# One core, gated linear attention and two MoE layers: attention tiles without warming matmuls, sigmoid tile by tile, a shorter routing chain, and the last two expert blocks in halves

**Profile.** How to read it: one execution, slowest core, us unless ns; L and a number is a source line. 1 busy time by engine, 2 the same in 40 slices (tenths; PEclk the granted TensorE clock), 3 DMA queues, 4 the chain that set the end, 5 groups by cost and what they waited for, 6 DMA issues and landing times.

```text
span 476.6 us, 9448 instructions
## 1 busy us (share of the span) xinstructions
PE 448.5 (94%) x2960; PEld 408.4 (86%) x2960; DVE 339.1 (71%) x726; ACT 226.0 (47%) x464; POOL 212.0 (44%) x222
## 2 busy tenths in 40 slices
PE   7998999889999999999999985799999999999984
PEld 2787788789999999999999972589999899998973
DVE  5698899799997667766776638866665656656560
ACT  3577655298876567657765738013222223300000
POOL 3476777321121111112111201897499985975010
PEclk9999999999999999999999998899999999999996
DMA  4965776311201000100010095345843348221000
GB/s 132 295 187 129 182 194 179 101 44 44 69 2 43 0 2 0 41 0 0 0 41 0 4 340 197 97 133 166 236 120 120 109 133 272 82 89 55 15 11 0
DMA packets 36210, 46.07 MB, mean 97 GB/s; under 512 B 15596, under 2 KB 29040, under 8 KB 36176
## 3 DMA queue, kind: packets, MB, share of 16 engines
q1 hardware_dynamic: 33396, 38.02, 27.4%
q0 software_dynamic: 1824, 5.09, 3.7%
q10 hardware_dynamic: 956, 2.51, 1.7%
HBM read 41.57 MB, written 5.08 MB: 98 GB/s over the span
## 4 chain that ended last, share of the span: by engine, by line
PE 87%; DVE 5%; ACT 2%; issue 2%; DMA 1%; POOL 1%; SPq 0%; DVEq 0%; POOLq 0%; ACTq 0%
PE ps L1268 19%; PE ps L1270 19%; PE ps L1269 19%; PE ps L1203 4%; PE ps L1147 3%; PE ps L1437 3%; PE ps L1284 2%; PE ps L1282 2%; PE ps L1211 2%; PE ps L1309 2%; PE ps L1170 2%; PE ps L1412 2%; PE ps L1410 2%; PE ps L1182 2%; PE ps L1193 1%
## 5 line engine op out<-in xcount | busy, mean ns | idle before, releaser
L549 POOL TENSOR_SCALAR u_buf<-u_buf 128x384 f32<-128x384 f32 x64 | 33.9, 530 | 149.7 <-ACT u_buf L669 149.7
L569 POOL TENSOR_TENSOR wts<-raw,wts 128x1024 fp32r<-128x1024 f32 (+2 forms) x39 | 84.4, 2206 | 7.2 <-ACT wts L741 7.1
L741 ACT ACTIVATE wts<-raw 128x1024 fp32r<-128x1024 f32 (+2 forms) x42 | 40.2, 983 | 82.3 <-DMA raw<-w 82.3
L901 DVE SCALAR_TENSOR_TENSOR n_buf<-u_buf 128x384 f32<-128x384 f32 x64 | 35.5, 555 | 37.6 <-POOL u_buf L549 37.6
L1268 PE MATMUL ps<-wts,g_hi 128*128 128x320 f32 x192 | 59.6, 310 | 2.3 <-DVE g_lo L918 2.3
L1270 PE MATMUL ps<-wts,g_lo 128*128 128x320 f32 x192 | 59.3, 309 | 0.0
L1269 PE MATMUL ps<-wts,g_hi 128*128 128x320 f32 x192 | 59.0, 307 | 0.0
L669 ACT ACTIVATE u_buf<-ps 128x384 f32<-128x384 f32 x64 | 31.4, 490 | 46.2 <-PE ps L1284 46.1
L1268 PE MATMUL ps<-wts,hT 128*128 x152 | 49.2, 324 | 2.3 <-DVE hT L1107 2.3
L1270 PE MATMUL ps<-wts,hT 128*128 x152 | 47.7, 314 | 0.0
L1269 PE MATMUL ps<-wts,hT 128*128 x152 | 47.6, 313 | 0.0
(11 more groups left out here) (223 smaller groups left out, 1153.8 us busy)
## 6 DMA issues: line engine op xcount, KB each, us to landing
raw<-w SPq DMA_DIRECT2D x14, 512.0 KB, 5.1
raw<-w SPq DMA_DIRECT2D x14, 480.0 KB, 5.0
raw<-w SPq DMA_DIRECT2D x14, 256.0 KB, 6.4
stage<-w_out SPq DMA_DIRECT2D x5, 480.0 KB
raw<-w SPq DMA_DIRECT2D x7, 320.0 KB, 7.0
stage<-w_in SPq DMA_DIRECT2D x4, 512.0 KB
kT_sb<-kT SPq DMA_DIRECT2D x24, 80.0 KB
sig_o<-o_gate ACTq DMA_DIRECT2D x3, 640.0 KB, 5.5
```

Source lines behind the costliest of these rows:

```text
L549: pool.tensor_scalar(u_buf[b][:], u_buf[b][:], E20, 0.0, ALU.min, ALU.max).then_inc(c_done, 1)
L569: pool.tensor_tensor(lo, src, hi.bitcast(F32), ALU.subtract).then_inc(raw_lo, 1)
L741: act.activation(hi, src, ACT.Copy).then_inc(raw_hi, 1)
L901: dve.scalar_tensor_tensor(out=n_buf[b][:], in0=u_buf[b][:], scalar=2.0, in1=u_buf[b][:], op0=ALU.add, op1=ALU.mult).then_inc(n_done, 1)
```

**Timings so far.**

| | before |
|---|---|
| device time, median of 3 executions | 477.6 us (476.71 to 477.64) |
| the profiled execution: own time / span | 478.7 us / 476.6 us |
| mean granted TensorE clock | 0.985 |
| TensorE busy | 448.5 us (94%) |
| VectorE / ScalarE / GpSimd busy | 339.1 / 226.0 / 212.0 us |
| chain of work that ended last, by engine | PE 87%, DVE 5%, ACT 2%, issue 2%, DMA 1%, POOL 1% |
| attention stage | from the start to about 92 us |
| Mish stage | about 92 to 280.5 us |
| routing, up to the first turned rows | 280.5 to 299.4 us |
| expert blocks | about 301 to 476.6 us |

**Computes.**

```python
for t in range(S):                                   # B=2, H=8, S=768, D=40
    m_new = np.maximum(f_gate[:, :, t] + m, i_gate[:, :, t])
    f_stab = np.exp(f_gate[:, :, t] + m - m_new)
    i_stab = np.exp(i_gate[:, :, t] - m_new)
    m = m_new
    C = f_stab * C + i_stab * np.einsum('bhd,bhe->bhde', vt, kt)
    n = f_stab * n + i_stab * kt
    h_tilde = np.einsum('bhde,bhe->bhd', C, qt)
    denom = np.maximum(np.abs(n . qt), 1.0)
    o = 1.0 / (1.0 + np.exp(-o_gate[:, :, t]))
    y[:, :, t] = o * h_tilde / denom
x = y as (1536, 320)
h = x @ w_in                                         # 320 x 2048
x = (h * np.tanh(np.log1p(np.exp(h)))) @ w_out       # 2048 x 320
e_idx = np.argmax(x @ w_gate, axis=1)                # 8 experts
gate_w = softmax(x @ w_gate)[e_idx]
eom = 1.0 / (1.0 + np.exp(-(x @ w_output_gate)))
out[token] = gate_w * eom[e_idx] * (np.maximum(x @ w1[e_idx], 0.0) @ w2[e_idx])
```

**Modification.**

- `WARM` goes from 1 to 0: the four single warming matmuls of a usual attention tile are gone; the double ones (`MORE_WARM`) at the first and last tile of a batch entry stay. One group of two at the start is gone too. Before the first gathered rows there are 18 warming matmuls where there were 10.
- The sigmoid of the output gate was one activation for four tiles, with a function table of its own. It is now made tile by tile, as exp, ln(1 + x), exp, in the table that is loaded already.
- For the first attention tile the rows are spread over the partitions by 16 small matmuls from on-chip data (`first_weights`), where they came from a row that a DMA had written (`mrow`).
- Routing: one of three VectorE steps on `at_blk` moves to ScalarE, the factor 128 moves into a constant, and two steps after the table become one.
- At the end of the Mish stage, the copies and turns of the three tiles of the last group start each by its own tile.
- The last two expert blocks: the second product of block 17 is cut in halves with the turning of block 18 between them, the copies of block 18 follow by halves, and its second product goes to another bank.

```diff
@@ -71,10 +71,10 @@
 MISH_PIECES = 2 * NKC + len(W_OUT_PIECES)
 
 
-WARM = 1
+WARM = 0
 MORE_WARM = 2
-START_WARM = (4, 1, 2, 4, 2, 8, 3)
-WARM_RANKS, WARM_ROWS, WARM_FIRST = 8, 10, 3
+START_WARM = (4, 1, 2, 4, 8, 3)
+WARM_RANKS, WARM_ROWS, WARM_FIRST = 8, 18, 3
 
 def build_program(nc, qT, kT, k_tok, v_tok, i_gate, f_gate, o_gate, w_in, w_out, w_gates, w1, w2, out):
     base = (nc.sbuf_base + 31) // 32 * 32
@@ -168,6 +168,7 @@
     x2T = small("x2T", [P, NKC * P], F32)
     last_row = small("last_row", [P, PR], F32)
     selx = small("selx", [64, TILES], F32R)
+    sel_row = small("sel_row", [NR, HEADS], F32R)
     rden = small("rden", [P, HEADS], F32)
     wg = small("wg", [P, NKC, 2 * EXPERTS], F32)
     logits = small("logits", [P, TILES, 2 * EXPERTS], F32)
...
@@ -480,7 +481,7 @@
             pool.iota(p_int[:], [[0, 1]], base=0, channel_multiplier=1).then_inc(consts, 1)
             pool.iota(iota_row[:], [[1, P]], base=0, channel_multiplier=0).then_inc(consts, 1)
             pool.iota(iota_blk[:], [[1, BLOCKS]], base=0, channel_multiplier=0).then_inc(consts, 1)
-            pool.iota(iota_tile[:], [[1, TILES]], base=0, channel_multiplier=0).then_inc(consts, 1)
+            pool.iota(iota_tile[:], [[P, TILES]], base=0, channel_multiplier=0).then_inc(consts, 1)
             pool.iota(blk_i[:], [[1, BLOCKS]], base=0, channel_multiplier=0).then_inc(consts, 1)
             pool.memset(marker[:], 0.0).then_inc(raw_lo, 1)
             n_split = 0
@@ -595,12 +596,17 @@
             def load_ogate(c):
                 act.dma_start(sig_o[:, 4 * c:4 * c + 4, :], o_gate[:, 4 * c:4 * c + 4, :]).then_inc(ogate_in[c], 16)
 
-            def open_gate(c):
-                act.wait_ge(ogate_in[c], 16)
-                act.activation(sig_o[:, 4 * c:4 * c + 4, :], sig_o[:, 4 * c:4 * c + 4, :], ACT.Sigmoid).then_inc(sig_ready, 1)
+            def open_gate(t):
+
+                act.wait_ge(ogate_in[t // 4], 16)
+                gate = sig_o[:, t, :]
+                act.activation(gate, gate, ACT.Exp, scale=-1.0).then_inc(sig_exp, 1)
+                act.wait_ge(sig_exp, t + 1)
+                act.activation(gate, gate, ACT.Ln, bias=1.0).then_inc(sig_ln, 1)
+                act.wait_ge(sig_ln, t + 1)
+                act.activation(gate, gate, ACT.Exp, scale=-1.0).then_inc(sig_ready, 1)
 
             load_ogate(0)
-            open_gate(0)
             act.preload_act_table_set("natural_log_exp_and_others")
             act.wait_ge(m_ready, 1)
             act.wait_ge(col_copied, 1)
@@ -643,17 +649,17 @@
                 act.activation(wts[:, a:a + w], stage[t % 2][:, 0:w], ACT.Copy).then_inc(piece_hi, 1)
 
             exps_of(0)
+            open_gate(0)
             exps_of(1)
             piece_lead(0)
+            open_gate(1)
             for t in range(1, TILES):
                 if t + 1 < TILES:
                     exps_of(t + 1)
                 turn_hi(t - 1)
                 piece_lead(t)
-                if t == 2:
-                    for c in range(1, 3):
-                        open_gate(c)
-                    act.preload_act_table_set("natural_log_exp_and_others")
+                if t + 1 < TILES:
+                    open_gate(t + 1)
 
 
             def slot(n, m, first=False, last=False):
@@ -721,13 +727,17 @@
                         keep_x2T(n - 1, (m - 5) // 2)
             for m in range(2):
                 slot(GROUPS, m, last=True)
-            keep_acc(GROUPS - 1)
+            act.wait_ge(x2_out, 16 * (GROUPS - 1))
+            act.wait_ge(x2_turned, GTILES * (GROUPS - 1))
+            for i in range(2):
+                act.wait_ge(acc_made, i + 1)
+                act.activation(x2_new[:, i, :], ps[:, ACC_PS + i, 0:DM], ACT.Copy).then_inc(x2_act, 1)
             last = (GROUPS - 1) * GTOK
             act.wait_ge(x2_act, 2 * GROUPS)
             act.dma_start(x2d[last:last + 2 * P, :].rearrange("(i p) n -> p i n", p=P), x2_new[:, 0:2, :]).then_inc(x2_out, 16)
             act.wait_ge(x2_dve, GROUPS)
             act.dma_start(x2d[last + 2 * P:TOKENS, :], x2_new[:, 2, :]).then_inc(x2_out, 16)
-            for i in range(GTILES):
+            for i in (0, 2):
                 act.wait_ge(x2_turned, GTILES * (GROUPS - 1) + i + 1)
                 act.activation(last_x2T[i][:], ps[:, H_PS + i, 0:NKC * P], ACT.Copy).then_inc(x2T_done, 1)
 
@@ -740,8 +750,11 @@
                 act.wait_ge(raw_in[e % SLOTS][j], raw_landed(e, j))
                 act.activation(hi, src, ACT.Copy).then_inc(raw_hi, 1)
 
-            for j in range(PIECES_PER_EXPERT):
+            for j in range(PIECES_PER_EXPERT - 1):
                 lead_raw(1, j)
+            act.wait_ge(blk_hot, 1)
+            act.activation(at_blk[:, :, 2, :], at_blk[:, :, 0, :], ACT.Copy, scale=p_col[:]).then_inc(blk_tok, 1)
+            lead_raw(1, PIECES_PER_EXPERT - 1)
             act.wait_ge(z_done, 1)
             act.activation(ez[:], z_sel[:], ACT.Exp, scale=-1.0).then_inc(ez_done, 1)
             for e in range(2, EXPERTS):
@@ -774,6 +787,7 @@
             dve.tensor_tensor_scan(ml96[:], i96[:], i96[:], NEG, ALU.max, ALU.max).then_inc(scan, 1)
             dve.wait_ge(consts, 4)
             dve.tensor_tensor(selx[:], ident[0:64, 0:TILES], ident[0:64, LOW:LOW + TILES], ALU.add).then_inc(selx_built, 1)
+            dve.tensor_copy(sel_row[:], ident[0:NR, 0:HEADS]).then_inc(selx_built, 1)
 
             def by_chunk(row):
                 return row.rearrange("o (b c q) -> o b q c", b=BATCH, q=HEADS)
@@ -857,7 +871,7 @@
                                          op1=ALU.max).then_inc(abs_done, 1)
                 if not is0(t):
                     dve.wait_ge(x_turned, t)
-                dve.wait_ge(sig_ready, t // 4 + 1)
+                dve.wait_ge(sig_ready, t + 1)
                 dve.tensor_tensor(heads(xtile), heads(y_sb)[:, :, 0:HD],
                                   sig_o[:, bass.ds(t, 1), :].rearrange("p a (h n) -> p (a h) n", h=HEADS),
                                   ALU.mult).then_inc(gated, 1)
@@ -958,6 +972,8 @@
             for m in range(2):
                 slot(GROUPS, m, last=True)
             keep_acc(GROUPS - 1)
+            dve.wait_ge(x2_turned, GTILES * (GROUPS - 1) + 2)
+            dve.tensor_copy(last_x2T[1][:], ps[:, H_PS + 1, 0:NKC * P]).then_inc(x2T_dve, 1)
             dve.wait_ge(consts, CONSTS)
             dve.tensor_copy(p_col[:], p_int[:]).then_inc(route, 1)
             dve.tensor_copy(blk_f[:], blk_i[:]).then_inc(route, 1)
@@ -1010,11 +1026,11 @@
             then(dve.tensor_copy(pos[:], pos_f[:]))
             then(dve.tensor_scalar(row_i[:], pos[:].bitcast(I32), P - 1, None, ALU.bitwise_and))
             then(dve.tensor_scalar(blk_of[:], pos[:].bitcast(I32), 7, None, ALU.logical_shift_right))
-            then(dve.tensor_tensor(at_blk[:, :, 0, :], iota_blk[:].unsqueeze(1).to_broadcast([P, TILES, BLOCKS]),
-                                   blk_of[:].unsqueeze(2).to_broadcast([P, TILES, BLOCKS]), ALU.is_equal))
+            dve.tensor_tensor(at_blk[:, :, 0, :], iota_blk[:].unsqueeze(1).to_broadcast([P, TILES, BLOCKS]),
+                              blk_of[:].unsqueeze(2).to_broadcast([P, TILES, BLOCKS]), ALU.is_equal).then_inc(blk_hot, 1)
+            dve.wait_ge(blk_hot, 1)
             dve.tensor_tensor(at_blk[:, :, 1, :], at_blk[:, :, 0, :],
                               iota_tile[:].unsqueeze(2).to_broadcast([P, TILES, BLOCKS]), ALU.mult).then_inc(rows_hot, 1)
-            dve.tensor_scalar(at_blk[:, :, 2, :], at_blk[:, :, 0, :], p_col[:], None, ALU.mult).then_inc(rows_hot, 1)
             half = TILES // 2
             for k in range(2):
                 c = slice(k * half, (k + 1) * half)
@@ -1025,11 +1041,10 @@
             found = ps[:, TOK_PS, 0:3 * BLOCKS].rearrange("p (k b) -> p k b", k=3)
             dve.wait_ge(rows_found, 1)
             then(dve.tensor_copy(tok_f[:], found[:, 2, :]))
-            then(dve.scalar_tensor_tensor(out=tok_f[:], in0=found[:, 1, :], scalar=float(P), in1=tok_f[:],
-                                          op0=ALU.mult, op1=ALU.add))
-            dve.tensor_copy(src_tok[:], tok_f[:]).then_inc(src_ready, 1)
+            dve.tensor_tensor(src_tok[:], found[:, 1, :], tok_f[:], ALU.add).then_inc(src_ready, 1)
             then(dve.tensor_scalar(pad_f[:], found[:, 0, :], -PAD_TOKEN, PAD_TOKEN, ALU.mult, ALU.add))
-            dve.tensor_tensor(row_tok[:], pad_f[:], tok_f[:], ALU.add).then_inc(src_ready, 1)
+            dve.wait_ge(src_ready, 1)
+            dve.tensor_tensor(row_tok[:], pad_f[:], src_tok[:], ALU.add).then_inc(src_ready, 1)
 
             then(dve.tensor_tensor(cmp[:], ends[0:1, :].unsqueeze(1).to_broadcast([1, BLOCKS, EXPERTS]),
                                    blk_f[:].unsqueeze(2).to_broadcast([1, BLOCKS, EXPERTS]), ALU.is_le))
@@ -1096,27 +1111,32 @@
                     dve.wait_ge(eh_made, 2 * b + 1 + k)
                     dve.tensor_copy(h_row[:, k * 512:(k + 1) * 512], ps[:, EH_PS + k, :]).then_inc(eh_done, 1)
 
```

(118 more changed lines are left out.)

**Outcome.** New time over old: 1.0614, so slower.

The changed kernel took 507.3 us in the median of 10 executions (505.23 to 512.5), against 478.6 us for the kernel before, measured beside it: a ratio of 1.0614, with a 95% interval of 1.0567 to 1.066. The change made the kernel slower by 6%. One of the ten executions of the kernel before took 512.59 us; the ratio leaves it out, and the last experiment says what is known of such executions.

What follows compares the result with a forecast made beforehand. In attention TensorE and VectorE were taken to share the limit, VectorE back to back at 6.14 us a tile. The savings summed to about 9.5 us, 9 kept, giving 468.6 us (465.5 to 472.5).

Steps and rivals of the forecast that it cites:

- that the clock would stay up: Attention: VectorE sets 6.14 us a tile, so removing warming matmuls costs nothing; a clock fall was given only 0.04.
- the rival: Attention: gaps drop the clock, TensorE's roughly 5 us passes VectorE's 6.14 by about 2, nine tiles, 486 us; slower 0.04.
- That the warming matmuls cost little in most tiles: Attention: VectorE works back to back at 6.14 us, so removing the warming matmuls gives almost nothing in most of twelve tiles.
- The 1.5 us that the prediction did take for the first tiles and the ends: Attention's first tiles and two ending a batch entry: TensorE or latency limits, so removing warming matmuls saves about 1.5 us.
- The sigmoid: Attention: the sigmoid of eight tiles and its table loads make VectorE wait 1.73 us; that goes, minus 1.7 us.
- The start: First attention tile: no more 2.46 us wait for the `mrow` transfer, partly taken by small matmuls; minus 1.5 us.
- The routing: Around routing: earlier copies 0.5 us, two short steps 0.4, higher clock on first gathered rows perhaps 0.5; minus 1.4 us.
- The end: Last expert blocks: turning block 18 inside block 17's product hides bare copies and keeps TensorE fed; minus 3.5 us.

Runs made afterwards that it cites:

- the last experiment: The changed kernel with single warming matmuls in tiles 0 to 2 only: 493.76, 493.87, 493.7 and 477.11 us; one kernel-before execution beside took 512.5 us.

**Why the prediction was wrong.**

It forecast 468.6 us (465.5 to 472.5) with 0.93 for faster; 507.3 us was measured. The main cause of the measured outcome is the granted clock of TensorE in the attention stage. Taking out the four single warming matmuls of a tile let it fall to its lower level (0.50) in the second or third tile, and it stayed there until the wide matmuls of the Mish stage, 109 us in the profiled execution. With those warming matmuls alone put back, everything else of the change kept, the kernel took 471.3 us at a clock of 1.00 in attention; with them alone taken out of the kernel before, it took 509.1 us. They are no sure protection: with them the kernel before still took 512 to 515 us in 4 of 24 executions, but without them all ten executions of the changed kernel took 505 us or more.

**The step that failed: that the clock would stay up.** The prediction reasoned that VectorE sets the 6.14 us of a tile, so that taking the warming matmuls away costs nothing. That holds only at the upper level. It named the fall of the clock as the strongest way to be wrong, gave it 0.04, and gave no ground for so small a chance. After the fall TensorE's records are busy for 106.00 of 106 us and the granted clock stays at 0.50, where the kernel before had them busy for 57.66 of 60 us (24 to 84 us) at 1.00; so the busy time of the records does not tell the level. The matmuls that are left in a tile come mostly 8 or 16 in a row with 41, 82 or 128 columns, some on 40 of the 128 rows, beside two of 512 columns. Where the clock rose in the runs, a row of wide ones was running: 12 warming matmuls of 512 columns (begun at 52.9 us, the clock at 1.00 by 55 us), 8 of them near the start of the changed kernel (begun at 12.4 us, 1.00 by 15.5 us), and the 384-column products of the Mish stage. Four such warming matmuls spread over a tile of 11.7 us didn't lift it. Which property counts (columns, rows, number type, weight loads) wasn't separated, and what sets the moment of a fall stays open.

The Trainium skill, "TensorE: Matmul & The Clock Gate", Part 1, says that the clock gate follows how busy TensorE has recently been and that activity releases it. Read as the busy share of a profile, the trace disagrees: 100% busy and half the clock for 106 us. The Trainium skill, on the same page under "Why this matters for your kernels", gives idle gaps as what drops the clock in mid-kernel; in the changed kernel it dropped near 22 us with no gap recorded in the 10 us before.

**The size of the rival was too small, by its own numbers.** It allowed about 2 us a tile for nine tiles, 486 us. But it put TensorE's work in a tile at roughly 5 us, and twice 5 us is 10 us, which passes 6.14 us by some 4 us and not by 2; nine such tiles would have given about 503 us. Measured, a tile took 10.26 us in place of 6.14 us, so 4.1 us more. The attention stage grew by 38.7 us against the kernel before, and by 40.7 us against the run with the warming matmuls put back.

**That the warming matmuls cost little in most tiles was right, and it should have weighed more.** The prediction read that VectorE sets 6.14 us per tile and that removing them gives almost nothing there. With none in tiles 6 to 11 and the clock still up, attention ended at 92.10 us, against 92.15 us with them in every tile. The change gave up a protection for a gain of next to nothing. The 1.5 us that the prediction did take for the first tiles and the ends is not borne out either: tiles 6 to 11, which include one end of a batch entry, gave 0.05 us, or 0.37 us counted from the first of them. In the first tiles nothing shows: with no warming matmuls in tiles 0 to 5, and the clock up until 31 us, the third tile's `prob` started at 28.86 us, against 28.53 us with them in every tile.

**The sigmoid: right.** Forecast 1.7 us. In the run with the warming matmuls put back, the fifth tile's `prob` starts at 41.06 us and not 43.03 us: 1.97 us, of which 0.26 us was there a tile earlier. So 1.7 us.

**The start: wrong, forecast 1.5 us, measured nothing.** With the warming matmuls put back, ScalarE's first exponential began at 11.73 us, against 11.69 us before. TensorE had the spread rows ready at 9.74 us, but ScalarE's own program waits for the `mrow` transfer ahead of that exponential, to start the loads of the output gate, and the change left that wait where it was. The trace of that run names it, in the timeline of ScalarE:

```profile
11.73 2.18 ACT L631 ACTIVATE exp_sb<-ps,gT 128x128 f32<-128x128 f32 x8 [4.27 <-DMA mrow<-mhl]
```

**The routing: the way was right, the size 0.6 us too small.** Forecast 1.4 us; with the warming matmuls put back, the same marks moved by 0.8 us (the last copies of the Mish stage), 0.4 us (up to the token table) and 0.8 us more up to the copy of the first block's hidden values: 2.0 us.

**The end: right.** The copies of the last block no longer stand bare on the chain. Forecast 3.5 us, measured 4.0 us, 12.03 us to 8.03 us from the last hidden product to the scaling of the last block.

All parts but the warming matmuls were forecast at 8.1 us and brought 7.9 us of the span, in part by luck: the missing 1.5 us of the start was made up by 0.6 us in the routing, 0.5 us at the end and smaller differences. One constant turned that into a loss of 29 us.

**What to carry to other kernels.**

Before matmuls that look like filler are removed, ask two things apart: what do they cost (here next to nothing, where another engine sets the pace), and what clock would be granted to what is left. A busy share of 100% stood beside the lower level here, so it does not answer the second: compare the matmuls that remain with those of a stretch where the trace shows which level they held alone. If there is no such stretch, the risk is not 0.04. And work out what the rival would cost from the prediction's own numbers: here that alone would have given a loss of 26 us, not of 8.

When a producer is moved off a transfer, look through the programs of all its readers for another wait on the same transfer.

**What the runs showed of the hardware.**

- The lower level stayed from the third tile of attention to its last, over 106 us with TensorE's records 100% busy. Four single 512-column warming matmuls in a tile did not lift it (0.50 over 52 us). With 12 in a row it rose about 2 us after the first of them, with 8 in a row near the start about 3 us after.
- The upper level did not hold reliably for such tiles: without warming matmuls it held for about 20 us after a burst in one trace, and for 32 us in another, up to the Mish stage. With one program the times were 483.5 to 501.9 us. No run shows what sets the moment of a fall; an idle microsecond stood before some falls and not before others.
- With the four warming matmuls in every tile the executions near 512 us were not gone: 4 of 24 in the kernel before.
- At the lower level the attention tile took 10.26 us and was paced by TensorE alone; at the upper one it took 6.14 us and was paced by VectorE.
